# Attention slots of two pairs of heads, with every attention matmul on one half of TensorE's columns

### What is the reference?

```python
for t in range(S):                                        # S = 768, D = 48
    kt, vt, rt = k[:, :, t], v[:, :, t], r[:, :, t]
    cur = einsum('bhd,bhe->bhde', u[None] * kt, vt)
    y[:, :, t] = einsum('bhd,bhde->bhe', rt, state + cur)
    state = w[None, :, :, None] * state + einsum('bhd,bhe->bhde', kt, vt)
x = y.transpose(0, 2, 1, 3).reshape(3072, 384)
h = maximum(maximum(x @ w1, x @ w2), x @ w3);  x = h @ w_out           # d_ff 768
xn = x / sqrt(mean(x * x) + 1e-06) * rms_g
g = xn @ w_gate;  out = (g * sigmoid(g) * (xn @ w_val)) @ w_out        # d_ff 1536
```

### Which lines change?

- A slot is one chunk of two pairs (`DUO = 2`), so a group has Q = 6 slots instead of 12. Five of the steps f carry them: one after w1 at f = 0 to 3, two at f = 4.
- A matmul names only one half of the output columns: partitions 0 to 63 or 64 to 127 of the bank (or 48 of them). In the built program such a matmul has a tile of 128 rows by 64 columns at column 0 or 64; before, all have 128 by 128. Halves alternate.
- Scores: 8 matmuls of 64 output columns for two pairs. With v: one matmul per head, into its own half, nothing added over heads. State: one matmul per half. New state: one matmul per head, 48 columns of v instead of 96.
- v is laid out plainly (384 columns a token instead of 640), and the order of heads changes so that the two pairs of a slot are neighbours.
- `rd` is a ring of three, `kd` and `A` rings of two, of twice the size each. The elementwise work is done for two pairs per instruction where its shape allows: `rd`, `kd`, the masked copy. `diagonal` (4 instructions), `sum_state` (4) and `take_y` (2 to 4) stay one per head or pair.
- In `attend` the waits for the state and for `kn` stand ahead of the wait for the mask.

The diff, cut to its core:

```diff
-PAIRS = (3, 0, 1, 2)
+DUO = 2
+DUOS = NPAIR // DUO
+Q = GC * DUOS
+HEADS = (6, 7, 0, 1, 2, 3, 4, 5)
-SLOTS = (("w1", "out"), ("w1", "w2", "out"), ("w1", "out"), ("w1", "w2", "out"), ("w1", "out"), ())
+SLOTS = (("w1",), ("w1",), ("w1",), ("w1",), ("w1", "out"), ())
...
-        rd = sb(att, "rd", [P, 4, C])
-        kd = sb(att, "kd", [P, 4, 2, C])
+        rd = sb(att, "rd", [P, 3, DUO, C])
+        kd = sb(att, "kd", [P, 2, 2, DUO, C])
-        A = sb(att, "A", [P, 4, 2, C])
+        A = sb(att, "A", [P, 2, DUO, 2, C])
...
-                for half in range(2):
-                    last = nc.tensor.matmul(bank[:, half * C:(half + 1) * C], kd[0:R, k % 4, half, :], rd[0:R, k % 4, :],
-                                            start=True, stop=True)
+                for e in range(DUO):
+                    for half in range(2):
+                        at = (2 * e + half) * C
+                        for u in (slice(0, HB), slice(HB, C)):
+                            last = nc.tensor.matmul(bank[u, at:at + C], kd[0:R, k % 2, half, e, u], rd[0:R, k % 3, e, :],
+                                                    start=True, stop=True)
...
-                vv = vbuf[:, j, pair, :]
-                for half in range(2):
-                    nc.tensor.matmul(bank[0:R, 0:C], vv[:, half * D:half * D + R], A[:, k % 4, half, :],
-                                     start=(half == 0), stop=(half == 1 and n == 0))
+                for e in range(DUO):
+                    x, at = DUO * (k % DUOS) + e, e * C
+                    for half, out in ((0, slice(0, HB)), (1, slice(HB, R))):
+                        col = (2 * x + half) * D
+                        last = nc.tensor.matmul(bank[out, at:at + C], vbuf[:, j, col:col + out.stop - out.start],
+                                                A[:, k % 2, e, half, :], start=True, stop=(n == 0))
+                    if n > 0:
+                        for out in (slice(0, HB), slice(HB, R)):
+                            last = nc.tensor.matmul(bank[out, at:at + C], T[0:R, x, out], rd[0:R, k % 3, e, :],
+                                                    start=False, stop=True)
+                if n < UPD:
+                    for e in range(DUO):
+                        x, at = DUO * (k % DUOS) + e, NEW + e * D
+                        for half, out in ((0, slice(0, D)), (1, slice(HB, R))):
+                            col = (2 * x + half) * D
+                            last = nc.tensor.matmul(bank[out, at:at + D], kn[:, n % 2, x, out], vbuf[:, j, col:col + D],
+                                                    start=True, stop=True)
...
-                wait(act, y_ready, q - 3)
+                wait(act, y_ready, q - 1)
...
-                nc.vector.copy_predicated(A[:, k % 4, :, :], mask[:, None].bitcast(U32).broadcast_to([P, 2, C]),
-                                          bank[:, 0:2 * C].rearrange("s (h t) -> s h t", h=2)).then_inc(masked, 1)
+                nc.vector.copy_predicated(A[:, k % 2].rearrange("s e h t -> s (e h) t"),
+                                          mask[:, None].bitcast(U32).broadcast_to([P, 2 * DUO, C]),
+                                          bank[:, 0:2 * DUO * C].rearrange("s (x t) -> s x t", t=C)).then_inc(masked, 1)
```

More of the change, by code:

```diff
@@ L206, in updates, with duo @@
         def updates(i, n, k):
-            return (UPD * i + n) * NPAIR + k % NPAIR + 1
+            return (UPD * i + n) * DUOS + k % DUOS + 1
+        def duo(k):
+            return slice(DUO * (k % DUOS), DUO * (k % DUOS) + DUO)
         def wA_at(tile, f, which, c, width=P):
@@ L228, in load_chunk @@
                 tok = (i * BC + GC * par + j) * C
-                wait(sp, y_ready, (number(i, par) - 1) * Q + (j + 1) * NPAIR)
+                wait(sp, y_ready, (number(i, par) - 1) * Q + (j + 1) * DUOS)
                 natural, done = natural_loaded[j], chunk_loaded[j]
@@ L301, in scale_k @@
                     return
-                wait(pool, y_ready, (number(i, par) * GC + j - 1) * NPAIR)
+                wait(pool, y_ready, (number(i, par) * GC + j - 1) * DUOS)
                 pool.wait_ge(pkn_ready, 1)
@@ L592, in take_y @@
                     act.wait_ge(y_ready, number(i, par) * Q + k + 1)
-                both = pair == 3 or j < GC - 1
-                for rows in (slice(0, R),) if both else (slice(0, D), slice(HB, R)):
-                    to = p3[rows, j] if pair == 3 else xraw[rows, pair, j * C:(j + 1) * C]
-                    last = nc.scalar.copy(to, bank[rows, 0:C])
+                for e in range(DUO):
+                    x = DUO * (k % DUOS) + e
+                    both = x == 0 or j < GC - 1
+                    for rows in (slice(0, R),) if both else (slice(0, D), slice(HB, R)):
+                        to = p3[rows, j] if x == 0 else xraw[rows, x - 1, j * C:(j + 1) * C]
+                        last = nc.scalar.copy(to, bank[rows, e * C:(e + 1) * C])
                 last.then_inc(y_evac, 1)
@@ L684, in _ @@
                 take_y(0, 0, k, FIRST_A[k % 3])
-                if 2 <= k < 11:
-                    wA_high((k - 2) // 3, (k - 2) % 3)
+                if 2 <= k < 5:
+                    for third in range(3):
+                        wA_high(k - 2, third)
             for c in range(KC):
@@ L778, in prep @@
             def prep(i, par, k):
-                j, pair = k // NPAIR, PAIRS[k % NPAIR]
-                if k % NPAIR == 0:
+                j, own = k // DUOS, duo(k)
+                if k % DUOS == 0:
                     chunk_is_loaded(dve, i, par, j)
                 for half, rows in ((0, slice(0, HB)), (1, slice(HB, R))):
-                    last = nc.vector.tensor_tensor(kd[rows, k % 4, half, :], kbuf[rows, j, pair, :], PK[rows, pair, :],
+                    last = nc.vector.tensor_tensor(kd[rows, k % 2, half], kbuf[rows, j, own, :], PK[rows, own, :],
                                                    ALU.mult)
@@ L878, in group @@
                         sum_current(nexti, nextpar, 0)
-                        for k in range(NPAIR):
+                        for k in range(2):
                             prep(nexti, nextpar, k)
```

100 lines of the change are left out of this document (47 added, 53 removed).

### What did one profiled run look like?

The page is one execution under the profiler, slowest core; times in us unless marked ns, Lnnn a source line. Parts: engine busy times, 40 slices in busy tenths (PEclk is TensorE's granted clock), DMA queues, the critical chain, the costliest instruction groups (busy, mean ns, idle before and its releaser), DMA issues.

```text
span 916.3 us, 13898 instructions
## 1 busy us (share of the span) xinstructions
PE 878.3 (96%) x4776; PEld 796.2 (87%) x4776; DVE 428.6 (47%) x985; ACT 318.6 (35%) x716; POOL 157.2 (17%) x197
## 2 busy tenths in 40 slices
PE   3689999999999999999989999999999999999998
PEld 3579999999999999999978888888888888888886
DVE  7977565546555564653552342252252342243221
ACT  2453333434333333433443532323233233233212
POOL 5542223232222333200323400000000000000000
PEclk9879999999999999999999999999999999999999
DMA  7263213121311311102222100000000000000000
GB/s 241 92 217 111 60 56 112 61 62 55 112 58 54 115 55 61 55 4 71 76 64 69 35 1 35 1 1 35 1 0 35 0 0 34 0 0 22 13 0 35
DMA packets 45142, 48.28 MB, mean 53 GB/s; under 512 B 3504, under 2 KB 36656, under 8 KB 45104
## 3 DMA queue, kind: packets, MB, share of 16 engines
q1 hardware_dynamic: 45104, 47.79, 16.4%
HBM read 41.88 MB, written 4.72 MB: 51 GB/s over the span
## 4 chain that ended last, share of the span: by engine, by line
PE 90%; DVE 6%; issue 2%; ACT 1%; DMA 0%; DVEq 0%; ACTq 0%
PE h_b L417 16%; PE h_b L419 15%; PE h_b L418 15%; PE y_b L417 8%; PE y_b L419 8%; PE y_b L418 8%; PE a_b L403 4%; PE s_b L388 4%; PE s_b L419 3%; PE s_b L418 3%; PE s_b L417 3%; PE a_b L407 2%; DVE kd L784 2%; PE a_b L411 1%; DVE xl L818 1%
## 5 line engine op out<-in xcount | busy, mean ns | idle before, releaser
L417 PE MATMUL h_b<-xh,Wh 128*128 128x384 f32 (+1 forms) x594 | 216.6, 365 | 5.4 <-DVE xl L818 4.1
L419 PE MATMUL h_b<-xh,Wl 128*128 128x384 f32 (+1 forms) x594 | 208.4, 351 | 0.0
L418 PE MATMUL h_b<-xl,Wh 128*128 128x384 f32 (+1 forms) x594 | 208.3, 351 | 0.0
L417 PE MATMUL y_b<-hh,Wh 128*128 128x512 f32 (+1 forms) x360 | 132.2, 367 | 0.2 <-DVE hl L993 0.2
L419 PE MATMUL y_b<-hh,Wl 128*128 128x512 f32 (+1 forms) x360 | 132.2, 367 | 0.0
L418 PE MATMUL y_b<-hl,Wh 128*128 128x512 f32 (+1 forms) x360 | 132.1, 367 | 0.0
L417 PEld LDWEIGHTS h_b<-xh,Wh 128*128 128x128 f32 x594 | 112.1, 189 | 13.2 <-issue 4.4
L418 PEld LDWEIGHTS h_b<-xl,Wh 128*128 128x128 f32 x594 | 112.3, 189 | 6.4
L419 PEld LDWEIGHTS h_b<-xh,Wl 128*128 128x128 f32 x594 | 111.9, 188 | 6.3
L720 ACT CAST hh<-hB 128x512 fp32r<-128x512 f32 x72 | 44.7, 621 | 163.0 <-DVE hB L988 160.9
L330 POOL TENSOR_TENSOR rd<-rbuf,PR 112x128 f32<-112x128 f32 x96 | 46.0, 481 | 270.0 <-PE a_b L411 236.5
(11 more groups left out here) (124 smaller groups left out, 1334.6 us busy)
## 6 DMA issues: line engine op xcount, KB each, us to landing
vbuf<-in_v SPq DMA_DIRECT2D x24, 320.0 KB, 4.0
kbuf<-in_kT SPq DMA_DIRECT2D x24, 256.0 KB, 3.5
rbuf<-in_rT SPq DMA_DIRECT2D x24, 256.0 KB, 3.7
rnbuf<-in_r SPq DMA_DIRECT2D x24, 192.0 KB, 2.4
knbuf<-in_k SPq DMA_DIRECT2D x24, 192.0 KB, 2.5
x<-in_wA SPq DMA_DIRECT2D x6, 768.0 KB, 7.0
out_t<-xraw SPq DMA_DIRECT2D x5, 768.0 KB, 3.7
wst<-in_gv SPq DMA_DIRECT2D x6, 384.0 KB, 3.1
```

What stands on the lines that cost most here:

```text
L417: nc.tensor.matmul(bank[:, 0:n], hi, xhi, start=first, stop=False)
L418: nc.tensor.matmul(bank[:, 0:n], hi, xlo, start=False, stop=False)
L419: return nc.tensor.matmul(bank[:, 0:n], lo, xhi, start=False, stop=last)
```

### How long did it take before?

| | us |
|---|---|
| median of 3 runs | 918.51 |
| profiled execution, its own time | 918.18 |
| its span, first to last instruction | 916.3 |
| TensorE busy | 878.3 (96%) |
| weight loads busy | 796.2 (87%) |
| VectorE busy | 428.6 (47%) |
| ScalarE busy | 318.6 (35%) |
| GpSimd busy | 157.2 (17%) |
| mean granted clock of TensorE | 0.989 of 2.4 GHz |

### What happened to the run time?

Faster: a run takes 1.3% less time than it did.

The changed kernel takes 907.74 us (median of 4 runs, 905.7 to 908.6) against 919.12 us (4 runs, 918.39 to 919.84): 0.9871 of the time before, 95% interval 0.9858 to 0.9883. The forecast was 908. The profiled execution took 905.7 us with a span of 904.0, where before had 918.18 and 916.3: 12.3 us less span.

A forecast was written before the change was run, and what follows sets the result against it. TensorE, busy 96% of the span, was taken to bound the kernel, VectorE the first 53 us. 918.2 - 25 (slots) + 14.7 (change of form) + 3 (group starts) - 3 (start-up) = 907.9, 908 us; range 890 to 942.

The forecast's parts named there:

- Halves run side by side: Scores in a slot on TensorE: 16 passes, two at a time, 8 steps of 0.11 = 0.88 us.
- Rivals C and D: TensorE's halves overlap only in part: 949 us, chance 0.10 (C); no overlap: 990 us, chance 0.08 (D).
- The slot's steps: TensorE in attention slots: 2.02 us for two pairs against 2.62, 0.60 saved in 42 slots, 25 us.
- The change of form: TensorE going from whole-array matmuls to halves and back: 98 times 0.15 us, 14.7 us lost.
- rival A: The change of form on TensorE costs next to nothing: 893 us, chance 0.17.
- B: Each change empties the array and lays the next weight load bare, 0.36 us: 929 us, chance 0.17.
- Other engines in the slots: VectorE, ScalarE and GpSimd in the groups: none on the path; predicated copy on 512 columns 0.71 us for two pairs.
- rival E: Overlap works, but larger slots wait for their own chain, 0.25 us in each of 42: 918 us, chance 0.12.
- Second scores of a group: At a group's start, later diagonals and masked copy delay the second scores: 0.4 us x 7, 3 us lost.
- Start-up: First 53 us, where VectorE binds: 3 us gained, bounds 5 gained and 3 lost; first big matmul near 50.
- the scaling of k: VectorE's product for k in the first 53 us: 0.3 to 0.6 us less per two pairs.

The follow-up runs named there:

- duo_whole: The changed kernel with every attention matmul back on all columns, v in the layout of before, slots of two pairs kept: 912.8 us, ratio 0.9939 to the kernel before.
- halves_pair: The kernel before, slots of one pair kept, with its attention matmuls on halves of the columns: 935.92 us, ratio 1.0178 to the kernel before.

### Why was the prediction right?

- **Halves run side by side** (8 steps of 0.11 for 16 passes): shown, 0.92 us. Rivals C and D are out. The half-by-half order even shows more overlap than I assumed.
- **The slot's steps** at 2.02 us: 2.29 less a round of 0.33 is 1.96. At 2.64 - 1.96 = 0.68 a slot, 42 slots would save 28.6 us, and 49 rounds take 16.2 of it again: 12.4, where 10.75 was measured. Slots without the update of the state save less (2.11 us for 2 x 1.11), which the 25 us left out as well.
- **The change of form** at 0.15 each, 0.30 a round: measured 0.33 a round, 0.09 in and 0.24 out. It falls between the bounds, and neither rival A (0) nor B (0.72 a round) holds. The Trainium skill's rule that a change of the tiling mode drains TensorE (TensorEngine Tiling (Array Packing), Key Properties) fits the 0.33 us a round, though no record shows the drain itself. The Trainium skill's rule on weight loads (TensorE: Matmul & The Clock Gate, Part 3) lets them overlap running matmuls only where the row group differs, or into the background buffer; halves of the columns share all rows, and 16 passes still took 8 steps (0.92 us), so the row group is not what decides here, and whether the buffer does no run shows.
- **Other engines in the slots**: the copy on 512 columns took 732 ns (710 predicted). In the middle of a group no slot waits for VectorE; rival E is out.

```profile
L815 DVE COPY_PREDICATED A<-hA,s_b 128x512 f32<-128x512 uint32 x44 | 32.2, 732 | 66.4 <-issue 58.7
```

- **Second scores of a group**: priced at 0.4 us at seven starts, 3 us. The mechanism was right, the idle time larger (1.07 us, where 0.5 to 0.8 was named), and it shows at three starts only: 2.76 us against 1.6 before, 1.2 lost.
- **Start-up**: 3 us gained was the price, between the bounds 5 and -3. It was 5.8 to the first big matmul, past the bound; of it 1.9 went again in the waits at 50.4 and 60.4 (4.36 against 2.43), so 3.9 net. duo_whole and halves_pair show that it is due to the slots of two pairs. The term that was mis-sized is the scaling of k: I credited it with 0.3 to 0.6 us less for two pairs, and it took 7.9 us less up to the first big matmul (15.2 for 23.1), about 1.3 less a slot. I priced it by a mean beside GpSimd, and saw one long stall, which stayed (3.97 us for 5.27). A second one, at 48.57, stood directly ahead of `x_low`, and the change moved it behind the first big matmul. I did not forecast that, so this part of the gain is luck. No run changes GpSimd's order alone, so what the second stall is worth by itself is not measured.
- **Missed**: the loop's turn, 3.6 us lost, and the waits on `y_evac`, 2.1 us gained. I looked for what each engine executes and not for the length of a loop's body, though the change put 20 matmuls in the place of 12. The sum of 907.9 lies 0.2 us from the median and 2.2 from the profiled execution, and it is as near as that partly because errors cancel: against the forecast, the loop lost 3.6; the waits on `y_evac` gave 2.1, the second scores 1.8, the start 0.9 and the slots 0.5 more than was priced.

### What carries over to other kernels?

Count a detour of TensorE into parts of its columns as work plus a fixed price a round (0.33 us here), and put enough into each round: one pair of heads broke even, two pairs saved 0.35 us. Inside a round the two halves need only stay near each other in the program; alternate them. When a change adds instructions to a loop's body, look at the first instruction behind each turn for a wait that nothing in the profile explains, and try the loop written out. And where a VectorE product takes far longer than its like, look which GpSimd instruction ends just before it does, and whether another order keeps the two apart.

### What did the runs show of the hardware?

- The halves of TensorE's columns run through their own matmuls apart: with one half's first in the program, the other was still at scores when the first had begun the product with v (174.01 to 174.17), and a slot took 2.87 us for 2.29.
- Into halves and back costs 0.33 us a round, 0.09 of it ahead of the first pass; from big matmuls to fp32 matmuls on all columns no pause shows (162.56 to 162.73, one step).
- VectorE's product for k takes 0.28 us on 128 columns and 0.41 on 256 where no GpSimd instruction is under way as it begins; beside one it is held up until that one, or a later one, has ended (4.81, 3.21 and 3.56 us beside splits of 3.4 us).
- A loop on TensorE whose code is fetched anew each time through (0.67 MB or more in the queue of instructions over the kernel) waited 1.3 to 2.2 us at its turns; one whose later times fetch nothing (0.36 MB) did not.
